# A routing search in six rounds of 31 levels, a last routing without a search, and first loads in another order

## The chip, the cores and the metric

The kernel runs on one core of a Trainium2 chip. The metric is the device time of one execution in microseconds, the median of the runs shown. The core has five engines with a queue each: TensorE (PE, with its weight loads as PEld), VectorE (DVE), ScalarE (ACT), GpSimd (POOL) and SyncE (SP). They meet at semaphores.

## The reference

```python
# 1. gated linear attention, B=4, H=8, S=768, D=48
f = 1 / (1 + exp(-f_logit))
for t in range(S):
    state = f[:, :, t, :, None] * state + einsum('bhd,bhe->bhde', k[:, :, t], v[:, :, t])
    y[:, :, t] = einsum('bhd,bhde->bhe', q[:, :, t], state)
# 2. x: 3072 x 384; softplus layer with 2048 hidden features
h = x @ w_in
x = (maximum(h, 0) + log1p(exp(-abs(h)))) @ w_out
# 3. 8 experts, capacity 384 tokens each; tokens go by the sorted logits
logits = x @ w_gate
for idx in argsort(-logits.flatten()):
    tok, e = idx // 8, idx % 8
    if assigned[tok] < 0 and counts[e] < 384:
        assigned[tok] = e; counts[e] += 1
for e in range(8):
    out[assigned == e] = maximum(x[assigned == e] @ w1[e], 0) @ w2[e]
```

## The kernel before

The attention is cut into 32 units (a pair of heads, half a sequence). Units 0 to 3 come first, in orders written out by hand for each engine (TENSOR_EARLY, SCALAR_EARLY, VECTOR_EARLY): F turns a unit's forget logits by TensorE, lim clamps them on VectorE, log takes their logarithm on ScalarE, Da to Dc are sums of logarithms, Xa to Xc their exponentials, Wa to Wc products with k and q, T, KV, S and Y the attention's own products. SyncE issues the small loads (load_f, load_kq, load_v, two or more DMAs each) in a written order. ScalarE's queue issues three large ones out of its hand-written order: wi (half of w_in, 1.5 MB), woT (w_out transposed, 3 MB, used by the gate product at the end of this stage) and wo (half of w_out). The other units run beside the softplus layer, whose 128 hidden tiles (L1465, L1480) fill the middle of the kernel.

Routing goes expert by expert without a sort. Each of the 8 routings (route, on VectorE) finds the logit above which the next expert is full, by a search over a range of keys: in a round VectorE compares the 24 token columns with TMAX levels at once (the tile above, 24 x TMAX elements, L1196 in the first round and L1192 in later ones), TensorE counts the hits per expert with 24 matmuls (L1567), VectorE makes a flag per level (L1198), TensorE adds the flags (L1570), and VectorE moves the lower end of the range (L1199, L1200, L1190). ROUNDS is 5 and TMAX 63, so 64^5 = 2^30 steps. Then come three more exchanges: sums (L1572, after L1203 to L1215), ties (L1576) and own (L1576 again), and the list of tokens, for which VectorE writes 24 one-hot tiles (L1268) and TensorE multiplies them (L1587). These exchanges are numbered points, j = 0 to 13: counts even, flags odd up to 9, then sums 10, TIES 11, OWN 12, LIST 13. At a point TensorE waits for s_rd, and VectorE goes on when s_rp says that the point is done.

Routing 0 runs beside the last rows of the softplus layer: ROWS_BESIDE says how many row matmuls (L1512) stand after each point. Routing kn+1 runs beside expert kn (beside): UP_DOWN is the order of its 57 TensorE items (9 transposes T, then 24 products U with w1 and 24 products D with w2), and POINT_AT[j] is the item in front of which point j stands. Points 0 and 1 stand near the end (53, 54) of the expert before that one.

After a list, ScalarE writes the token numbers (list_out, which waits until the rows of the expert before last are stored, s_stored), GpSimd gathers the tokens' rows (rows_in) and, from widx, the weights (weights_in); it scatters the results (rows_back) after ScalarE's rows_of has evicted them (s_y). The queue of GpSimd is, for each expert: rows_back, weights_in twice, rows_in.

Of the kernel before, what the change touches and what calls it, by code (L numbers as in the profile page):

```python
# [5 lines left out]
ALU = mybir.AluOpType  # L6
# [7 lines left out]
P = 128  # L14
# [39 lines left out]

NC = N // P
CAP = N // E
ROUNDS = 5
TMAX = 63
KEY_SPAN = 4.0
LAST_STEP = KEY_SPAN / (TMAX + 1) ** ROUNDS  # L60

# [14 lines left out]
    for n in range(KT if kind == "U" else ST)]  # L76


POINT_AT = (53, 54, 11, 12, 16, 17, 22, 23, 27, 28, 33, 37, 40, 47)
UPS_BEFORE_LIST = sum(m == ("U", m[1], KT - 1) for m in UP_DOWN[:POINT_AT[LIST]])  # L80

ROWS_FIRST = (3, 2, 7)
ROWS_BESIDE = [1, 4] * (ROUNDS - 1) + [1, 5, 3, 3]
ROWS_BESIDE += [FT * TT - sum(ROWS_FIRST) - sum(ROWS_BESIDE), 0]


# [6 lines left out]
def order(text):  # L95
# [11 lines left out]


SCALAR_EARLY = order("""
    log0 wi0 Xa0 Xb0 T0 log1 Xc0 Xa1 KV0 Xb1 log2 Xc1 woT0 Xa2 Y0 T1 KV1 Xb2 log3 Xc2 log4 wo0 T2 Xa3 Y1  # L110
    KV2 Xb3 Xc3 Y2 X24 log5 T3 X34 KV3 X44 Y3 X25 X35""")


VECTOR_EARLY = order("""
# [63 lines left out]
def build(nc, q, k, v, f, w_in, w_out, w_outT, w_gate, w1, w2, cst, lmask, out):  # L178
    with ExitStack() as ctx:
# [279 lines left out]
        def _(sp_):  # L459
# [19 lines left out]
            def load_kq(u):  # L479
                if u < 3:  # L480
                    sp_.wait_ge(s_padkq, 2 * u + 2)
                else:
                    wait_products(sp_, u - 3, 7)
                for tile, whole in ((kin, k), (qin, q)):
                    src, hf = half(whole, u)
                    for hd in range(2):
                        sp_.dma_start(tile[64 * hd:64 * hd + D, u % 3, :],
                                      src[hd][:, hf * TOK:(hf + 1) * TOK]).then_inc(s_kq[u % 3], 16)

            def load_v(u):  # L490
                src, hf = half(v, u)
                if u >= 3:
                    sp_.wait_ge(s_Y, 2 * (u - 2))
                sp_.dma_start(vin[:, u % 3, :, :], src[:, hf * TT:(hf + 1) * TT, :]).then_inc(s_v[u % 3], 16)
# [16 lines left out]
            load_kq(0)  # L511
            load_f(1)
            load_v(0)
            load_kq(1)
            for r in range(2):
                sp_.dma_start(leafmask[64 * r:64 * r + CK, :],
                              cst[64 * r:64 * r + CK, P + 64 * r:P + 64 * r + CK]).then_inc(s_masks, 16)
                sp_.dma_start(levmask[64 * r:64 * r + CK, :, :],
                              lmask[64 * r:64 * r + CK, :, HB * r:HB * r + HB]).then_inc(s_masks, 16)
            load_f(2)  # L520
            load_v(1)
            load_kq(2)
            load_v(2)
# [301 lines left out]
        def _(act):  # L825
# [56 lines left out]
            for name, u in SCALAR_EARLY:  # L882
                if name in PARTS:
                    evict(name, u)
                    if (name, u) == ("Y", PAIRS - 1):
                        act.wait_ge(s_yev, 2 * PAIRS)
                        features_out(act, u, 1)
                elif name == "wi":
                    load_wi(nc.scalar, 0)
                elif name == "woT":  # L890
                    act.dma_start(woT, w_outT.rearrange("(k p) f -> p k f", p=P)).then_inc(s_woT, 16)
                elif name == "wo":
                    load_wo(nc.scalar, 0)
                elif name == "log":
                    prep_a(act, u, 1 if early(u) else 0)
                else:
                    prep_a(act, u, {"Xa": 2, "Xb": 3, "Xc": 4, "X2": 2, "X3": 3, "X4": 4}[name])
# [19 lines left out]

            def list_out(kn, slot):

                act.wait_ge(s_rp, kn * POINTS + LIST + 1)  # L920
                if not isinstance(kn, int) or kn:
                    act.wait_ge(s_stored, kn)
                nc.scalar.activation(idx[:, slot, :], ring[:, 2, 288:288 + ST], ACT.Copy, bias=float(N // 2)).then_inc(s_list, 1)
# [6 lines left out]
            def expert(kn):  # L930
                for kk in range(KT):
                    act.wait_ge(s_mT, kn * KT + kk + 1)
                    nc.scalar.activation(xgT[:, kk, :], turned[kk][:, 0:CAP], ACT.Copy).then_inc(s_xgT, 1)  # L933
                if kn:
                    rows_of(kn - 1)
                for ft in range(FT2):
                    if kn < E - 1 and ft == UPS_BEFORE_LIST:
                        list_out(kn + 1, (kn + 1) % 2)
                    act.wait_ge(s_mh, kn * FT2 + ft + 1)
                    nc.scalar.activation(hid[:, ft, :], h_ps[:, ft % 2, 0:CAP], ACT.Relu).then_inc(s_hr, 1)  # L940
                if kn < E - 1 and UPS_BEFORE_LIST == FT2:
                    list_out(kn + 1, (kn + 1) % 2)

            list_out(0, 0)
# [8 lines left out]
        def _(dve):  # L953
# [94 lines left out]
            def note(ins):  # L1048

                ins.then_inc(s_chain, 1)  # L1050
                steps_done[0] += 1
# [102 lines left out]
            link(nc.vector.tensor_scalar(bits[:, 2:3], bits[:, 1:2], -1.0, float(254 << 23), ALU.mult, ALU.add))  # L1154
            link(nc.vector.tensor_scalar(weff[:, :], top[:, :], big_all[:, 2:3], None, ALU.mult))

            def route(kn, slot):

                def chain(ins):
                    link(ins)

                def ready(ins, point):
                    ins.then_inc(s_rd, 1)
                    if (kn, point) == (0, 0):
                        note(nc.vector.tensor_scalar(key[:, :, :], logits[:, :, :], big_all[:, 2:3], None, ALU.mult))
                    dve.wait_ge(s_rp, kn * POINTS + point + 1)

                V = nc.vector  # L1170

# [51 lines left out]
                if not isinstance(kn, int) or kn > 1:  # L1223
# [17 lines left out]
                                            op0=ALU.mult, op1=ALU.add))  # L1241
                chain(V.scalar_tensor_tensor(out=pen[:, :], in0=es[:, :], scalar=-FAR, in1=pen[:, :],
                                             op0=ALU.mult, op1=ALU.add))
                dve.wait_ge(s_rp, kn * POINTS + TIES + 1)

                chain(V.scalar_tensor_tensor(out=sel[:, :], in0=ring[:, 2, 32:32 + NC], scalar=need[:, 0:1],
                                             in1=tie[:, :], op0=ALU.is_le, op1=ALU.mult))
# [5 lines left out]
                                     ALU.add).then_inc(s_rd, 1)  # L1253
                note(V.scalar_tensor_tensor(out=taken[:, :], in0=sel[:, :], scalar=FAR, in1=taken[:, :],
                                            op0=ALU.mult, op1=ALU.add))
                dve.wait_ge(s_rp, kn * POINTS + OWN + 1)

                chain(V.tensor_tensor(pos[:, :], ring[:, 2, 160:160 + NC], tie[:, :], ALU.mult))
                chain(V.tensor_scalar(high[:, :], pos[:, :], float(P), None, ALU.is_gt))
                chain(V.scalar_tensor_tensor(out=high[:, :], in0=pos[:, :], scalar=float(2 * P), in1=high[:, :],  # L1260
                                             op0=ALU.is_gt, op1=ALU.add))
                chain(V.scalar_tensor_tensor(out=low[:, :], in0=high[:, :], scalar=-float(P), in1=pos[:, :],
                                             op0=ALU.mult, op1=ALU.add))
                for m in range(ST):
                    note(V.scalar_tensor_tensor(out=where[:, :, m], in0=high[:, :], scalar=float(m),
                                                in1=tokno[:, :], op0=ALU.is_equal, op1=ALU.mult))
                for c in range(NC):
                    last = V.tensor_scalar(onelow[:, c, :], lowno_b[:, :], low[:, c:c + 1], None, ALU.is_equal)  # L1268
                    if c == NC // 2 - 1:
                        last.then_inc(s_half, 1)  # L1270
                last.then_inc(s_rd, 1)

            route(0, 0)

            for kn in range(1, E):
                route(kn, kn % 2)

        @block.tensor
        def _(pe):
# [155 lines left out]
            def gate_product():  # L1435


                pe.wait_ge(s_woT, 32)
                pe.wait_ge(s_exp, 7 * (PAIRS - 1) + 3)
                wide = F1 // QUARTERS  # L1440
                for kk in range(KT):
                    for j in range(QUARTERS):
                        last = nc.tensor.matmul(x2_ps[j * QC:(j + 1) * QC, 0, 0:wide], wg[:, kk, :],
                                                woT[:, kk, j * wide:(j + 1) * wide], start=(kk == 0), stop=(kk == KT - 1))
                last.then_inc(s_gate, 1)
# [112 lines left out]
            def point(kn, j):  # L1558

                if (kn, j) != (0, LIST):  # L1560
                    pe.wait_ge(s_rd, kn * POINTS + j + 1)
                if j < 2 * ROUNDS:
                    if j % 2 == 0:

# [75 lines left out]
            def beside(kn, par, half):  # L1640


                for m in range(len(UP_DOWN)):
                    for j in range(POINTS):
                        routed = kn + 1 if j >= 2 else kn + 2
                        if POINT_AT[j] == m and routed < E:
                            if j == 2:

                                pe.wait_ge(s_xgT, (kn + 1) * KT)
                            point(routed, j)  # L1650
                    product(kn, par, half, m)
# [53 lines left out]
```

## Time and profile before

| | |
|---|---|
| median of 3 runs | 1035.52 us (1034.26 to 1035.96) |
| the profiled execution | 1032.23 us |
| its span | 1030.4 us |
| granted TensorE clock, mean | 0.98 |
| PE busy | 981.4 us (95%) |
| DVE busy | 542.5 us (53%) |
| ACT busy | 456.6 us (44%) |
| POOL busy | 290.4 us (28%) |

The span goes from the first to the last instruction on the chip, and the device time lies a little around it. Busy is the time in which an engine executes; TensorE's ends are modelled, and its matmuls overlap, so its work is best read from starts. A row of a timeline gives the start, the time covered, the engine and line, what is written and read, how many instructions were merged, and in brackets the idle time before with what ended it. An f32 product of an expert shows as two records, so "x2" is one product.

### The profile page before, as it was taken

Reading aid. Unit: us, or ns where it says so; the run is one execution under the profiler, and the core shown is the slowest. Engines: PE = TensorE matmul, PEld = TensorE weight load, DVE = VectorE, ACT = ScalarE, POOL = GpSimd, SP = SyncE. Lnnn points to the kernel's source line nnn. Section 1 sums busy time; section 2 is a strip of 40 time slices with the busy share of each in tenths; the row PEclk is TensorE's granted clock in tenths of the full one; section 3 lists DMA queues with packets and bytes.
Section 4 is the critical chain, followed back from the end, with each engine's and each line's share of the span. In section 5 each row is a group of like instructions: output and inputs, shape, how many; then the busy total and the mean of one; then the engine's idle time right before and its main releaser. Section 6 shows DMA issues by size and latency. Waiting matters only on the chain.

```text
span 1030.4 us, 23297 instructions
## 1 busy us (share of the span) xinstructions
PE 981.4 (95%) x9422; PEld 593.6 (58%) x9422; DVE 542.5 (53%) x1442; ACT 456.6 (44%) x1078; POOL 290.4 (28%) x282
## 2 busy tenths in 40 slices
PE   6779999999999999999999999997999999999996
PEld 4646655565566566656556555554565565565553
DVE  5665454554454455445445422366756757757600
ACT  5556566657657666666666635401111111111120
POOL 1155223433343243343335300001113022122221
PEclk9789999999999999999999999998999999999998
DMA  6761211211211211211210000004314314223220
GB/s 185 218 194 32 58 32 46 65 31 39 73 31 36 70 36 31 63 50 30 61 51 14 30 13 24 1 16 154 131 40 161 130 48 153 110 76 146 82 111 24
DMA packets 51307, 74.47 MB, mean 72 GB/s; under 512 B 27008, under 2 KB 45568, under 8 KB 48768
## 3 DMA queue, kind: packets, MB, share of 16 engines
q1 hardware_dynamic: 43504, 31.98, 11.0%
q0 software_dynamic: 5376, 34.61, 9.2%
q10 hardware_dynamic: 2320, 6.40, 1.8%
q8 instruction: 75, 1.23, 0.5%
q14 instruction: 32, 0.26, 0.1%
HBM read 58.80 MB, written 9.44 MB: 66 GB/s over the span
## 4 chain that ended last, share of the span: by engine, by line
PE 86%; DVE 8%; issue 2%; DMA 2%; ACT 1%; SPq 1%; POOL 1%; DVEq 0%; POOLq 0%; ACTq 0%
PE banks L1465 24%; PE banks L1480 23%; PE banks L1613 10%; PE banks L1623 7%; PE banks L1392 3%; PE banks L1567 3%; PE banks L1512 3%; DVE work L1268 3%; PE banks L1412 2%; PE banks L1387 2%; PE banks L1429 2%; PE banks L1636 2%; PE banks L1370 1%; PE banks L1357 1%; PE banks L1602 1%
## 5 line engine op out<-in xcount | busy, mean ns | idle before, releaser
L1465 PE MATMUL banks<-xT,wi 128*128 128x384 f32 x768 | 274.1, 495 | 2.5 <-DVE g L1026 1.4
L1480 PE MATMUL banks<-wo,g 128*128 128x392 f32 x672 | 245.4, 501 | 0.0
L718 POOL TENSOR_TENSOR work<-work 128x384 f32<-128x384 f32 x112 | 131.8, 1198 | 246.3 <-ACT work L634 235.5
L1465 PEld LDWEIGHTS banks<-xT,wi 128*128 128x128 f32 x768 | 140.4, 190 | 96.4 <-DVE work L1026 5.9
L1480 PEld LDWEIGHTS banks<-wo,g 128*128 128x128 f32 x672 | 121.2, 190 | 74.0
L831 ACT ACTIVATE sp<-banks 128x384 f32<-128x384 f32 x128 | 62.7, 490 | 202.1 <-PE banks L1465 202.1
L1613 PE MATMUL banks<-work 128*128 128x384 f32 x384 | 144.6, 507 | 0.4 <-ACT work L933 0.2
L1026 DVE SCALAR_TENSOR_TENSOR g<-banks,sp 128x384 f32<-128x384 f32 x112 | 62.1, 554 | 144.9 <-ACT sp L835 144.9
L724 POOL TENSOR_TENSOR work<-work 128x384 f32<-128x384 f32 x84 | 84.6, 1021 | 126.1 <-ACT work L641 126.1
L1623 PE MATMUL banks<-work 128*128 128x384 f32 x336 | 118.3, 491 | 0.0
L940 ACT ACTIVATE work<-banks 128x384 f32<-128x384 f32 x64 | 31.4, 490 | 170.6 <-PE banks L1613 170.6
L583 DVE TENSOR_TENSOR work<-work 128x384 f32<-128x384 f32 x140 | 86.5, 651 | 0.0
L1613 PEld LDWEIGHTS banks<-work 128*128 128x128 f32 x384 | 66.7, 191 | 33.8 <-issue 2.5
L1623 PEld LDWEIGHTS banks<-work 128*128 128x128 f32 x336 | 62.3, 190 | 40.1
L833 ACT ACTIVATE sp<-sp 128x384 f32<-128x384 f32 x128 | 66.9, 523 | 4.0
L835 ACT ACTIVATE sp<-sp 128x384 f32<-128x384 f32 x128 | 66.9, 523 | 4.1
L605 DVE TENSOR_TENSOR_SCAN work<-chunkstart,work 128x384 f32<-128x384 f32 x28 | 28.4, 1014 | 61.4 <-ACT work L692 61.4
L991 DVE TENSOR_TENSOR_SCAN work<-work 112x336 f32<-112x336 f32 x32 | 40.4, 1262 | 34.6 <-ACT work L864 34.5
L791 POOL DMA_INDIRECT work<-in_w,widx x16 | 15.8, 987 | 150.7 <-DVE widx L1225 148.3
L1192 DVE SCALAR_TENSOR_TENSOR work<-con,lo,weff 128x1512 bf16<-128x1512 f32 x32 | 57.4, 1794 | 1.1
L634 ACT ACTIVATE work<-work 128x384 f32<-128x384 f32 x112 | 51.7, 508 | 5.3 <-DVE work L583 5.3
L1017 DVE COPY_PREDICATED work<-levmask,banks 128x96 f32<-128x96 uint32 x192 | 50.5, 263 | 6.6
(172 smaller groups left out, 1020.3 us busy)
## 6 DMA issues: line engine op xcount, KB each, us to landing
work<-in_f SPq DMA_DIRECT2D x64, 72.0 KB, 2.1
work<-in_k SPq DMA_DIRECT2D x64, 72.0 KB, 2.0
work<-in_q SPq DMA_DIRECT2D x64, 72.0 KB, 2.0
work<-in_v SPq DMA_DIRECT2D x32, 144.0 KB, 2.2
x_rows<-x2s SPq DMA_DIRECT2D x7, 576.0 KB, 3.3
xT<-work SPq DMA_DIRECT2D x94, 36.0 KB, 1.9
work<-in_w_outT ACTq DMA_DIRECT2D x1, 3072.0 KB, 12.9
wi<-in_w_in ACTq DMA_DIRECT2D x1, 1536.0 KB, 8.7
```

Source lines behind the costliest of these rows:

```text
L583: nc.vector.tensor_tensor(by_group(diff[:, m % 3, :], n), view, view[:, :, ref:ref + 1].broadcast_to([P, TOK // n, n]), ALU.subtract).then ...
L718: ops.tensor_tensor(dst[rows, z, :], src[rows, s, :], expo[rows, (7 * u + e) % EXPO, :], ALU.mult).then_inc(done, 1)
L724: ops.tensor_tensor(lev[rows, z, j, :].rearrange(halves, h=2, n=n), halves_of(s, n)[rows], expo[rows, (7 * u + j + 3) % EXPO, :].rearrange ...
L831: nc.scalar.activation(sp[:, m, :], h_ps[:, m, 0:TOK], ACT.Abs).then_inc(s_abs, 1)
L833: nc.scalar.activation(sp[:, m, :], sp[:, m, :], ACT.Exp, scale=-1.0).then_inc(s_ex, 1)
L835: nc.scalar.activation(sp[:, m, :], sp[:, m, :], ACT.Ln, bias=1.0).then_inc(s_ln, 1)
L1026: nc.vector.scalar_tensor_tensor(out=g_last[:, ft, :] if late else g[:, n % 4, :], in0=h_ps[:, n % 2, 0:TOK], scalar=0.0, in1=sp[:, n % 2, :],
L1192: ready(V.scalar_tensor_tensor(out=above, in0=tried, scalar=floor, in1=of_all, op0=ALU.add, op1=ALU.is_le), 2 * r)
L1465: last = nc.tensor.matmul(h_ps[:, n % 2, 0:TOK], wi[:, kk, ft * P:(ft + 1) * P], xT[:, t % 2, kk, :], start=(kk == 0), stop=(kk == KT - 1))
L1480: last = nc.tensor.matmul(x2_ps[:, m, 0:OW], g[:, n % 4, m * P:(m + 1) * P], wo[:, ft, :], start=(ft == 0), stop=(ft == FT - 1))
L1613: last = nc.tensor.matmul(h_ps[:, a % 2, 0:CAP], w1_sb[:, par, n, a * P:(a + 1) * P], xgT[:, n, :], start=(n == 0), stop=(n == KT - 1))
L1623: last = nc.tensor.matmul(x2_ps[:, n, 0:DM], hid[:, a, n * P:(n + 1) * P], w2_sb[:, par, a, :], start=(a == 0), stop=(a == FT2 - 1))
```

## The change

The search gets ROUNDS = 6 and TMAX = 31, again 32^6 = 2^30 steps. There are two more points (TIES 13, OWN 14, LIST 15), and POINT_AT and ROWS_BESIDE are set anew: three products or rows after a flag instead of four. The last routing (kn = 7) is a function of its own, route_last: the one expert with room gets all tokens that nobody took, so only the points OWN and LIST are left, at items 16 and 30 of expert 6. The loads of the first stage change places: SyncE issues load_f(2) ahead of load_kq(1) and the masks; ScalarE issues wi after Xc0, woT in three pieces, and wo after KV2.

```diff
-ROUNDS = 5
-TMAX = 63
+ROUNDS = 6
+TMAX = 31
...
-POINT_AT = (53, 54, 11, 12, 16, 17, 22, 23, 27, 28, 33, 37, 40, 47)
-UPS_BEFORE_LIST = sum(m == ("U", m[1], KT - 1) for m in UP_DOWN[:POINT_AT[LIST]])
+POINT_AT = (53, 54, 11, 12, 15, 16, 19, 20, 23, 24, 27, 28, 32, 36, 39, 46)
+
+LAST_POINT_AT = {OWN: 16, LIST: 30}
+def ups_before_list(kn):
+    at = LAST_POINT_AT[LIST] if kn + 1 == E - 1 else POINT_AT[LIST]
+    return sum(m == ("U", m[1], KT - 1) for m in UP_DOWN[:at])
+
+def point_number(kn, j):
+    return kn * POINTS + (sorted(LAST_POINT_AT).index(j) if kn == E - 1 else j) + 1
...
-ROWS_BESIDE = [1, 4] * (ROUNDS - 1) + [1, 5, 3, 3]
+ROWS_BESIDE = [1, 3] * (ROUNDS - 1) + [1, 5, 3, 3]
...
 SCALAR_EARLY = order("""
-    log0 wi0 Xa0 Xb0 T0 log1 Xc0 Xa1 KV0 Xb1 log2 Xc1 woT0 Xa2 Y0 T1 KV1 Xb2 log3 Xc2 log4 wo0 T2 Xa3 Y1
-    KV2 Xb3 Xc3 Y2 X24 log5 T3 X34 KV3 X44 Y3 X25 X35""")
+    log0 Xa0 Xb0 T0 log1 Xc0 wi0 Xa1 KV0 Xb1 log2 Xc1 woT0 Xa2 Y0 T1 KV1 woT1 Xb2 log3 Xc2 log4 woT2 T2 Xa3
+    Y1 KV2 wo0 Xb3 Xc3 Y2 T3 X24 log5 KV3 X34 X44 Y3 X25 X35""")
...
             load_v(0)
+            load_f(2)
             load_kq(1)
...
-            load_f(2)
             load_v(1)
...
-                    act.dma_start(woT, w_outT.rearrange("(k p) f -> p k f", p=P)).then_inc(s_woT, 16)
+                    act.dma_start(woT[:, u, :], w_outT.rearrange("(k p) f -> p k f", p=P)[:, u, :]).then_inc(s_woT, 16)
...
-                act.wait_ge(s_rp, kn * POINTS + LIST + 1)
+                act.wait_ge(s_rp, point_number(kn, LIST))
...
+            def route_last(kn, slot):
+                V = nc.vector
+                link(V.scalar_tensor_tensor(out=u8[:, :], in0=pen[:, :], scalar=0.0, in1=rev, op0=ALU.is_ge,
+                                            op1=ALU.mult))
+                link(V.tensor_reduce(full[:, :], u8[:, :], AX.X, ALU.max))
+                dve.wait_ge(s_y, kn)
+                V.tensor_scalar(widx[:, slot:slot + 1], full[:, :], -float(P), wrow, ALU.mult,
+                                ALU.add).then_inc(s_star, 1)
+                link(V.tensor_scalar(high[:, :], taken[:, :], 0.0, None, ALU.is_equal))
+                link(V.scalar_tensor_tensor(out=tie[:, :], in0=asg[:, :], scalar=full[:, 0:1], in1=high[:, :],
+                                            op0=ALU.is_equal, op1=ALU.max))
+                V.tensor_tensor_scan(run[:, 1:NC + 1], ones[:, 0:NC], tie[:, :], 0.0, ALU.mult,
+                                     ALU.add).then_inc(s_rd, 1)
+                dve.wait_ge(s_rp, point_number(kn, OWN))
+                list_of_own()
 
             route(0, 0)
-
-            for kn in range(1, E):
+            for kn in range(1, E - 1):
                 route(kn, kn % 2)
+            route_last(E - 1, (E - 1) % 2)
...
-                        if POINT_AT[j] == m and routed < E:
+                        at = POINT_AT[j] if routed < E - 1 else LAST_POINT_AT.get(j)
+                        if routed < E and at == m:
```

list_of_own is the end of route as it was (L1258 to L1271), from the positions to the 24 one-hot tiles.

## Rows read from the trace of the kernel before

**Rows 1.** The page, part 1: busy time, share of the span, instructions
```profile
PE 981.4 (95%) x9422; PEld 593.6 (58%) x9422; DVE 542.5 (53%) x1442; ACT 456.6 (44%) x1078; POOL 290.4 (28%) x282
```

**Rows 2.** Timeline of the start: TensorE, VectorE, both load queues; a DMA row
```profile
16.95 0.82 PE L1303 MATMUL banks<-ident,work 112*128 112x112 f32 x3 [3.94 <-DMA work<-in_f]
...
31.32 0.27 PE L1387 MATMUL banks<-work 48*64 48x64 f32 x2 [1.51 <-issue]
...
37.05 0.66 PE L1429 MATMUL banks<-work 64*48 64x64 f32 x17 [1.57 <-issue]
...
24.70 0.50 DVE L591 TENSOR_SCALAR sp<-banks 128x336 f32<-128x336 f32 x1
...
10.61 1.05 SPq L476 DMA_DIRECT2D work<-in_f  x2
...
15.91 0.89 SPq L476 DMA_DIRECT2D work<-in_f  x2
...
6.12 0.41 ACTq L450 DMA_DIRECT2D wi<-in_w_in  x1
...
wi<-in_w_in ACTq DMA_DIRECT2D x1, 1536.0 KB, 8.7
```

**Rows 3.** Timeline of TensorE in expert 1 (start, duration, what)
```profile
746.91 0.92 PE L1567 MATMUL banks<-work,best_wide 128*128 128x63 bf16 x24
747.67 0.89 PE L1623 MATMUL banks<-work 128*128 128x384 f32 x2
...
753.14 0.92 PE L1567 MATMUL banks<-work,best_wide 128*128 128x63 bf16 x24
...
757.56 0.92 PE L1567 MATMUL banks<-work,best_wide 128*128 128x63 bf16 x24
...
768.27 0.19 PE L1570 MATMUL banks<-flag,ones_b 128*128 128x63 bf16 x1
...
771.91 0.18 PE L1572 MATMUL banks<-ones_b,sums 128*128 128x1 bf16 x1
...
782.14 0.76 PE L1587 MATMUL banks<-where,work 128*128 128x3 f16 x24 [0.62 <-DVE work L1268]
782.76 0.89 PE L1613 MATMUL banks<-work 128*128 128x384 f32 x2
783.49 3.39 PE L1623 MATMUL banks<-work 128*128 128x384 f32 x10
786.72 0.92 PE L1567 MATMUL banks<-work,best_wide 128*128 128x63 bf16 x24
```

**Rows 4.** Timeline of VectorE in the same stretch
```profile
744.24 0.36 DVE L1179 TENSOR_TENSOR best_wide<-con,bstar 128x192 bf16<-128x192 f32 x1
744.63 1.73 DVE L1196 TENSOR_TENSOR work<-weff,con 128x1512 bf16<-128x1512 f32 x1
...
755.62 1.79 DVE L1192 SCALAR_TENSOR_TENSOR work<-con,lo,weff 128x1512 bf16<-128x1512 f32 x1
```

**Rows 5.** Timeline of TensorE: routing 0, then the end of routing 6 and the last expert
```profile
669.27 0.92 PE L1567 MATMUL banks<-work,best_wide 128*128 128x63 bf16 x24
...
691.97 0.18 PE L1572 MATMUL banks<-ones_b,sums 128*128 128x1 bf16 x1
...
941.46 0.76 PE L1587 MATMUL banks<-where,work 128*128 128x3 f16 x24 [0.62 <-DVE work L1268]
...
988.48 1.20 PE L1602 MATMUL banks<-ident,work 128*128 128x128 f32 x9
```

**Rows 6.** Timeline of ScalarE and GpSimd while expert 6 begins
```profile
951.32 1.15 ACT L928 ACTIVATE work<-banks 128x1152 f32<-128x1152 f32 x1
...
955.91 1.40 POOL L801 DMA_INDIRECT out<-work,idx  x1 [0.30 <-issue]
```

**Rows 7.** Stretches of 3 us: busy by engine, granted clock (PEclk), DMA
```profile
core 0: us, PE busy (x) PEld busy (x) DVE busy (x) ACT busy (x) POOL busy (x), PEclk, DMA share, GB/s
...
702.00:705.00 3.00, 0.02 (x1) 0.00 (x0) 2.83 (x7) 0.17 (x1) 1.12 (x2) 0.63 0.01 5
705.00:708.00 3.00, 1.90 (x27) 1.77 (x28) 1.05 (x3) 0.00 (x0) 2.39 (x3) 0.50 0.46 132
708.00:711.00 3.00, 2.15 (x10) 1.17 (x8) 2.20 (x4) 0.70 (x2) 0.90 (x1) 0.50 0.74 205
```

More of the change, by code:

```diff
@@ L936, in expert @@
                 for ft in range(FT2):
-                    if kn < E - 1 and ft == UPS_BEFORE_LIST:
+                    if kn < E - 1 and ft == ups_before_list(kn):
                         list_out(kn + 1, (kn + 1) % 2)
@@ L940, in expert @@
                     nc.scalar.activation(hid[:, ft, :], h_ps[:, ft % 2, 0:CAP], ACT.Relu).then_inc(s_hr, 1)
-                if kn < E - 1 and UPS_BEFORE_LIST == FT2:
+                if kn < E - 1 and ups_before_list(kn) == FT2:
                     list_out(kn + 1, (kn + 1) % 2)
@@ L1155, in _, with list_of_own @@
             link(nc.vector.tensor_scalar(weff[:, :], top[:, :], big_all[:, 2:3], None, ALU.mult))
+            def list_of_own():
+                V = nc.vector
+                link(V.tensor_tensor(pos[:, :], ring[:, 2, 160:160 + NC], tie[:, :], ALU.mult))
+                link(V.tensor_scalar(high[:, :], pos[:, :], float(P), None, ALU.is_gt))
+                link(V.scalar_tensor_tensor(out=high[:, :], in0=pos[:, :], scalar=float(2 * P), in1=high[:, :],
+                                             op0=ALU.is_gt, op1=ALU.add))
+                link(V.scalar_tensor_tensor(out=low[:, :], in0=high[:, :], scalar=-float(P), in1=pos[:, :],
+                                             op0=ALU.mult, op1=ALU.add))
+                for m in range(ST):
+                    note(V.scalar_tensor_tensor(out=where[:, :, m], in0=high[:, :], scalar=float(m),
+                                                in1=tokno[:, :], op0=ALU.is_equal, op1=ALU.mult))
+                for c in range(NC):
+                    last = V.tensor_scalar(onelow[:, c, :], lowno_b[:, :], low[:, c:c + 1], None, ALU.is_equal)
+                    if c == NC // 2 - 1:
+                        last.then_inc(s_half, 1)
+                last.then_inc(s_rd, 1)
             def route(kn, slot):
@@ L1167, in ready @@
                         note(nc.vector.tensor_scalar(key[:, :, :], logits[:, :, :], big_all[:, 2:3], None, ALU.mult))
-                    dve.wait_ge(s_rp, kn * POINTS + point + 1)
+                    dve.wait_ge(s_rp, point_number(kn, point))
                 V = nc.vector
@@ L1243, in route @@
                                              op0=ALU.mult, op1=ALU.add))
-                dve.wait_ge(s_rp, kn * POINTS + TIES + 1)
+                dve.wait_ge(s_rp, point_number(kn, TIES))
                 chain(V.scalar_tensor_tensor(out=sel[:, :], in0=ring[:, 2, 32:32 + NC], scalar=need[:, 0:1],
@@ L1255, in route @@
                                             op0=ALU.mult, op1=ALU.add))
[L1256 to L1270, printed above, removed]
@@ L1271, in route @@
-                last.then_inc(s_rd, 1)
+                dve.wait_ge(s_rp, point_number(kn, OWN))
+                list_of_own()
+            def route_last(kn, slot):
+                V = nc.vector
+                link(V.scalar_tensor_tensor(out=u8[:, :], in0=pen[:, :], scalar=0.0, in1=rev, op0=ALU.is_ge,
[9 more added lines that the diff above has]
+                                     ALU.add).then_inc(s_rd, 1)
+                dve.wait_ge(s_rp, point_number(kn, OWN))
+                list_of_own()
@@ L1435, in gate_product @@
             def gate_product():
-                pe.wait_ge(s_woT, 32)
+                pe.wait_ge(s_woT, 16 * (KT + 1))
                 pe.wait_ge(s_exp, 7 * (PAIRS - 1) + 3)
@@ L1560, in point @@
                 if (kn, j) != (0, LIST):
-                    pe.wait_ge(s_rd, kn * POINTS + j + 1)
+                    pe.wait_ge(s_rd, point_number(kn, j))
                 if j < 2 * ROUNDS:
```

## Prediction

> **What bounds the kernel now.** I read the page first, then the waits of TensorE, then the timelines of the two stretches that the diff touches. TensorE is busy for 95% of the span [rows 1], so an edit pays only where it takes work from TensorE, or where TensorE stands still. At the start it does: 3.94 us in front of the transposes of unit 2's logits, because their load (fin, L476) has not landed, and twice about 1.5 us with no releaser [rows 2]. In the routing stretch hardly any idle is shown, so I took the start times of one whole expert apart [rows 3]: from its first count matmul to the next expert's it is 39.81 us (746.91 to 786.72).
>
> Prices from [rows 3]. A count point (24 matmuls, L1567) holds TensorE for 0.76 us (746.91 to 747.67), 31.7 ns each. A product is two records: the first after a bf16 group takes 0.73 us (782.76 to 783.49), each of the five after it (786.72 - 783.49) / 5 = 0.647. A flag matmul takes 0.03, so a flag stands 0.76 + 0.73 = 1.49 us behind its count. In a round TensorE's own work is 0.76 + 0.73 + 0.03 + 0.73 + 3 x 0.647 = 4.19 us. VectorE's chain is longer: the flag matmul starts at 753.14 + 1.49 = 754.63, the comparison "above" at 755.62 (0.99 later), it takes 1.79, and TensorE counts 0.15 after it, at 757.56 [rows 3, 4]: 1.49 + 0.99 + 1.79 + 0.15 = 4.42, the measured round. So VectorE's chain sets it, with 0.2 us of stall.
>
> **The search in 6 rounds of 31.** The comparison shrinks from 1512 to 744 elements. From the 192-element operation (0.36 us) to the 1512-element one (1.73) the slope is 1.038 ns an element [rows 4], so 744 elements take 0.36 + 552 x 0.00104 = 0.93 us, and 0.99 in the form with two operations (1.79 against 1.73). A count matmul with 31 columns is not in the trace. Its bounds are 31.7 ns (63 columns) and 25.8 ns (3 columns: 24 list matmuls from 782.14 to 782.76, [rows 3]). I take 26, the near end: of the 31.7 ns the 63 columns are 26.3 at the full 2.4 GHz, which leaves 5.4; 31 columns with the same 5.4 are 18.3, under the floor of the 3-column group. A count point is then 0.62 us.
> The Trainium skill (TensorE: Matmul & The Clock Gate, "Wait — 56ns, not 53.3ns?") says that matmuls never start less than about 25 ns apart, however few their columns; the 25.8 ns agree, and by it a point would be 0.60 instead of 0.62.
> With three products after the flag instead of four, a round is 0.62 + 0.73 + 0.03 + 0.73 + 2 x 0.647 = 3.40 us on TensorE, and 1.35 + 0.92 + 0.99 + 0.15 = 3.41 on VectorE (0.92: the 0.99 less about 0.02 to 0.03 for each of three operations that drop from 63 to 31 columns). The two meet.
> One expert from its first count: the second count at 6.09 (753.14 - 746.91 = 6.23, less 0.14). Four rounds of 3.40 give 19.69, the last flag 21.04. From there to sums VectorE needed 3.64 us (768.27 to 771.91), now 3.57. That lay beside five products (3.3 us) and now lies beside four (2.65 us): a stall of 0.9 us where there was 0.3. Sums at 24.61. From sums to the list 10.23 us as before (771.91 to 782.14; VectorE sets its end, TensorE idles 0.62 in front of it): 34.84, against 35.23. After the list 0.62 + 0.73 + 6 x 0.647 = 5.23, one product more than before: a period of 40.07 us, **0.26 longer**. The sixth round costs what the shorter comparison saves, as the products that hid the tail were taken to hide the sixth round.
> Added up: routing 0 takes 22.70 us from first count to sums (669.27 to 691.97, [rows 5]); now five rounds of 3.45 (a product there is 0.66), 1.36 and 3.57 are 22.18: -0.5, kept, since it ends in the last rows' copy, store and gather. Expert 0 +0.4 (0.65 for the product moved behind the list, 0.24 back before it), experts 1 to 4 +1.0, expert 5 up to its list -0.4. The search alone: **+0.5**.
>
> **The last routing.** It loses counts, flags, sums and ties; its own and list points stand at products 16 and 30. From the list point before it (941.46) to the transposes of the last expert (988.48) it is 47.0 us now [rows 5]. Left are 59 products x 0.647 = 38.2, the transposes 1.4 (the 6.23 above less flag, count and five products), two list points 1.24 and three first products 0.25: 41.1. **-5.9 us**, if nothing new is waited for. What could be: the own point needs VectorE, which waits for s_y 7. ScalarE gives it after 951.32 + 1.15 [rows 6], and four operations of 0.2 us follow, 953.4. The transposes began at 941.46 + 4.58 + 3.64 = 949.7, and product 16 comes 1.4 + 4.5 us behind, 955.6: hidden by 2 us. The list point comes 14 products (9.1 us) behind the own point; the chain between them was 0.62 longer than seven products, 5.3 us: hidden, and that stall goes. ScalarE's list_out waits for s_stored 7, expert 5's rows in DRAM. Their last scatter is issued by 955.91 + 1.40 = 957.3 [rows 6], the list is at 964.8: covered unless storing takes 7 us. Behind list_out stand the ReLUs, for which TensorE would wait at once. The weights of expert 7 and their place in GpSimd's queue come earlier; no row waits for them.
>
> **The loads at the start.** load_f(2) is issued at 6.0 instead of 10.61, and the first half of w_in by ScalarE at about 13.2 (behind Xc0) instead of 6.12 [rows 2]. So the transposes of unit 2 start at 16.95 - 3.94 = 13.0. What is late next: load_f(3), issued at 15.91 in both. The half of w_in takes 8.7 us, 13.2 to about 22, right across it. load_f(2) had that load beside it and took 16.95 - 10.61 = 6.3 us; by that f(3) is there at 22.2. VectorE clamps it 0.9 later, 23.1, where it did so at 24.70 [rows 2]: of 3.94 us 1.6 are kept. Bounds: nothing (f(3) or f(4) taking 8 us), and all 3.94. The two pauses with no releaser end at 31.32 and 37.05, beside the loads of w_out^T and w_out; the first will again have a piece of w_out^T beside it, the second perhaps none: I take 0.8, between 0 and 3.0. The start: **-2.4 us**, between 0 and -7. kq(1) and the masks go 0.9 us later into the queue, into a time without a bulk load, and cost nothing.
> The Trainium skill (DMA: Bandwidth & Descriptors, "Queues, rings and completion order") says that a DMA engine serves the queue rows in turns, a packet at a time. That is a way in which SP's small loads get stuck beside ScalarE's bulk load; the 6.3 us agree, and by it w_in's new place delays f(3), the second rival below.
>
> **Sum.** +0.5 - 5.9 - 2.4 = -7.8 us. The profiled execution took 1032.23 us (1.8 around its span), so 1024.4 for its like. The median of the runs shown is 1035.52, 3.3 above it; the same difference gives **1027.7 us**. The measurement tells 0.2% (2.1 us) from no change.
>
> **Rivals.**
> 1. The forecast, with its own range 1024.5 to 1030.0. Chance 0.55.
> 2. The wait only moves: f(3), f(4) and kq(2) land behind w_in, and nothing of the start is kept: -5.4, 1030.1. For it: the 6.3 us. Against: VectorE is 2 us from needing f(3). 0.18.
> 3. The start gives all: 3.94, and both pauses go (3.0): -12.3, 1023.2. For it: the bulk loads are cut in pieces. Against: the same bytes fall into a shorter time. 0.13.
> 4. The count matmul does not shrink with its columns: 0.14 us on both chains in 6 rounds of 7 routings, +5.9: -1.9, 1033.6. Against it the 3-column group. 0.08.
> 5. Slower: the stalls of 0.9 us before sums and 0.6 before the list let TensorE's clock fall in each expert. It fell to 0.5 after TensorE had worked 0.02 of the 3 us from 702 [rows 7], and stayed there for two such rows, 6 us at half speed, which cost 3. In six experts that is +18: 1045.7. It decides from the third expert on. Against: 0.9 us is no such pause, and the clock held through stalls of 0.6. 0.04.
> The last 0.02 lie on either side. Range 1022.5 to 1033.0; faster 0.89, same 0.07, slower 0.04.
>
> **What would show it.** Counts: 24 in 0.62 us. "above" at 0.99. Rounds of 3.4, flag to sums 3.57 with 0.9 idle before L1572, periods of 40.1. From the list of routing 6 to the last transposes 41.1. Unit 2's transposes at 13.0 without a wait, unit 3's behind a wait of about 3 us. The prediction is wrong if a period is far from 40.1 (the count's price or the tail chain), if TensorE waits at the own or list point of the last routing, or if the first hidden product starts outside 55 to 62 us.

## The result and the profile after

| | before | after |
|---|---|---|
| median, first comparison | 1034.89 us (4 runs) | 1025.2 us (4 runs, 1023.7 to 1027.29) |
| ratio | | 0.9907, 95% interval 0.9886 to 0.9928 |
| a second comparison | 1035.58 us (11 runs) | 1026.87 us (6 runs), ratio 0.9922, 0.9899 to 0.9945 |
| profiled execution, its span | 1032.23, 1030.4 us | 1024.56, 1022.8 us |

The change makes the kernel 8 to 10 us faster. The forecast was 7.8 us. It lies inside both intervals (7.4 to 11.8 us and 5.7 to 10.5 us), and the spans of the two profiled executions differ by 7.6. The parts did not come as forecast, though. First the page of the changed kernel, its part 1; it answers to [rows 1].

```profile
PE 971.8 (95%) x9468; PEld 588.2 (58%) x9468; DVE 502.9 (49%) x1421; ACT 456.6 (45%) x1078; POOL 286.0 (28%) x282
```

VectorE loses 40 us of work, and that alone shortens nothing. Next the timeline of TensorE in expert 1 of the changed kernel, which answers to [rows 3]: L1599 is the count, L1602 the flag, L1604 sums, L1619 the list.

```profile
746.18 0.76 PE L1599 MATMUL banks<-work,best_wide 128*128 128x31 bf16 x24
746.79 0.89 PE L1655 MATMUL banks<-work 128*128 128x384 f32 x2
747.51 0.18 PE L1602 MATMUL banks<-flag,ones_b 128*128 128x31 bf16 x1
747.54 2.18 PE L1655 MATMUL banks<-work 128*128 128x384 f32 x6
749.56 1.15 PE L1634 MATMUL banks<-ident,work 128*128 128x128 f32 x9
...
752.09 0.76 PE L1599 MATMUL banks<-work,best_wide 128*128 128x31 bf16 x24
...
755.49 0.76 PE L1599 MATMUL banks<-work,best_wide 128*128 128x31 bf16 x24
...
766.99 0.18 PE L1602 MATMUL banks<-flag,ones_b 128*128 128x31 bf16 x1
...
770.54 0.18 PE L1604 MATMUL banks<-ones_b,sums 128*128 128x1 bf16 x1 [0.69 <-DVE sums L1243]
...
780.77 0.76 PE L1619 MATMUL banks<-where,work 128*128 128x3 f16 x24 [0.62 <-DVE work L1180]
...
785.99 0.76 PE L1599 MATMUL banks<-work,best_wide 128*128 128x31 bf16 x24
```

A count group holds TensorE for 0.61 us (746.18 to 746.79; forecast 0.62). A round is 3.40 us (752.09 to 755.49; forecast 3.40). Flag to sums takes 3.55 (forecast 3.57), and in front of sums stands the new idle, 0.69 in the row (forecast 0.9). The row counts from the modelled end of the product before it. By start times, as the forecast counted, it is 3.55 less 0.03 for the flag and 2.67 for four products, 0.85. The period is 39.81 us (746.18 to 785.99), exactly that of before and not 40.07. VectorE's timeline has the comparison at the forecast 0.99, with 744 elements:

```profile
754.35 0.99 DVE L1220 SCALAR_TENSOR_TENSOR work<-con,lo,weff 128x744 bf16<-128x744 f32 x1
```

Now TensorE at the end of the routing stretch of the changed kernel, which answers to [rows 5]. From the list of routing 6 (940.04) to the last expert's transposes (980.87) it is 40.8 us, where it was 47.0. Neither the own point (L1608) nor the list point of the last routing has an idle in brackets.

```profile
940.04 0.76 PE L1619 MATMUL banks<-where,work 128*128 128x3 f16 x24 [0.62 <-DVE work L1180]
...
953.59 0.18 PE L1608 MATMUL banks<-tie,upto_b 128*128 128x24 bf16 x1
...
962.76 0.75 PE L1619 MATMUL banks<-where,work 128*128 128x3 f16 x24
...
980.87 1.15 PE L1634 MATMUL banks<-ident,work 128*128 128x128 f32 x9
```

Last the start of the changed kernel, against [rows 2]: rows of TensorE, of ScalarE's queue and of VectorE. The 3.94 us in front of unit 2 (now 13.23) are gone, and 5.06 us stand in front of unit 3 (23.19, later than the 22.48 of before). Of the two pauses the first is gone and the second is not. The half of w_in is issued at 12.36, and VectorE clamps unit 3's logits at 24.05.

```profile
13.23 0.51 PE L1335 MATMUL banks<-ident,work 112*128 112x112 f32 x3
...
23.19 0.82 PE L1335 MATMUL banks<-ident,work 112*128 112x112 f32 x3 [5.06 <-DMA work<-in_f]
...
36.86 0.48 PE L1461 MATMUL banks<-work 64*48 64x64 f32 x17 [1.48 <-issue]
...
59.69 2.17 PE L1497 MATMUL banks<-xT,wi 128*128 128x384 f32 x6
...
12.36 0.41 ACTq L460 DMA_DIRECT2D wi<-in_w_in  x1
...
24.05 0.51 DVE L601 TENSOR_SCALAR sp<-banks 128x336 f32<-128x336 f32 x1 [3.67 <-PE banks L1335]
```

The first hidden product starts at 59.69 instead of 61.73. So this pair of profiles shows 2.0 us at the start and 6.2 at the end. The stretch between them became 0.6 us longer.

### The profile page after: what moved, and what is told of

The parts are those of the page before. It is cut to its first block, busy times and chain, and to the rows that moved or that the text cites. A ratio compares the mean times of both kernels' runs of the same rounds, so it can differ in the third digit from the quotient of the medians.

```text
span 1022.8 us, 23371 instructions
## 1 busy us (share of the span) xinstructions
PE 971.8 (95%) x9468; PEld 588.2 (58%) x9468; DVE 502.9 (49%) x1421; ACT 456.6 (45%) x1078; POOL 286.0 (28%) x282
## 3 DMA queue, kind: packets, MB, share of 16 engines
q8 instruction: 75, 1.23, 0.5%
## 4 chain that ended last, share of the span: by engine, by line
PE 87%; DVE 6%; DMA 1%; ACT 1%; SPq 1%; issue 1%; POOL 0%; POOLq 0%; ACTq 0%; DVEq 0%
PE banks L1497 24%; PE banks L1512 23%; PE banks L1645 11%; PE banks L1655 9%; PE banks L1424 3%; PE banks L1544 3%; PE banks L1599 2%; DVE work L1180 2%; PE banks L1444 2%; PE banks L1461 2%; PE banks L1419 2%; PE banks L1668 2%; PE banks L1402 2%; PE banks L1389 1%; PE banks L1634 1%
## 5 line engine op out<-in xcount | busy, mean ns | idle before, releaser
L801 POOL DMA_INDIRECT work<-in_w,widx x16 | 15.8, 986 | 134.9 <-DVE widx L1253 129.2
L811 POOL DMA_INDIRECT out<-work,idx x24 | 27.1, 1129 | 86.4 <-ACT work L938 57.6
```

## The experiments

Twelve runs follow, ten of new kernels and one more of each of the two old ones. Each has one profile. The table cuts the profiles into stretches, all read from start times of TensorE: (a) start of the first hidden product; (b) first count to the second list group of routing 0; (c) from there to the list of routing 1; (d) mean of the five list-to-list periods after it; (e) list of routing 6 to the transposes of the last expert. The column "clock back" is the time from the second list group of routing 0, where (c) begins, until TensorE's granted clock is back from 0.5 to 1.0, read from windows of 1 us. Between (a) and the first count it is 607.4 to 607.6 us in before, after and the three parts, and from the last transposes to the end 41.9.

| kernel | a | b | c | clock back | d | e | ratio (95%) |
|---|---|---|---|---|---|---|---|
| before | 61.73 | 32.29 | 40.78 | 11.5 | 39.82 | 47.02 | |
| before_again | 62.96 | 32.30 | 40.82 | 11.5 | 39.93 | 47.12 | 0.9988 (0.9974 to 1.0001) |
| loads_only | 62.72 | 32.29 | 42.35 | 14.6 | 39.86 | 47.20 | 0.9992 (0.9981 to 1.0002) |
| w_in_alone | 63.27 | 32.29 | 40.98 | 11.4 | 39.93 | 47.23 | 0.9994 (0.9983 to 1.0006) |
| search_only | 62.12 | 31.39 | 42.80 | 15.7 | 39.82 | 47.61 | 1.0003 (0.9991 to 1.0014) |
| last_only | 63.18 | 32.30 | 42.00 | 13.6 | 39.86 | 40.41 | 0.9916 (0.9903 to 0.993) |
| after | 59.69 | 31.39 | 42.42 | 14.9 | 39.82 | 40.83 | 0.9907 (0.9886 to 0.9928) |
| after_again | 58.85 | 31.39 | 42.29 | 14.6 | 39.81 | 40.82 | 0.9922 (0.9899 to 0.9945) |
| wi_old_place | 58.18 | 31.39 | 42.79 | 15.6 | 39.82 | 40.83 | 0.9898 (0.9883 to 0.9913) |
| wi_behind_unit2 | 58.59 | 31.39 | 42.38 | 14.8 | 39.81 | 40.82 | 0.9896 (0.9874 to 0.9919) |
| kept_warm | 60.88 | 31.40 | 42.88 | 15.9 | 39.82 | 40.83 | 0.9904 (0.989 to 0.9919) |
| product_back | 62.09 | 31.39 | 41.64 | 12.7 | 39.22 | 40.43 | 0.9888 (0.9862 to 0.9913) |
| best1 | 59.46 | 31.38 | 42.86 | 15.8 | 39.18 | 40.50 | 0.9874 (0.985 to 0.9898) |
| best2 | 58.48 | 31.39 | 39.74 | 4.2 | 39.25 | 40.36 | 0.9852 (0.9837 to 0.9866) |

**The three parts alone.** loads_only is the kernel before with the diff's edits to SCALAR_EARLY, woT and load_f(2).

```diff
-    log0 wi0 Xa0 Xb0 T0 log1 Xc0 Xa1 KV0 Xb1 log2 Xc1 woT0 ...
+    log0 Xa0 Xb0 T0 log1 Xc0 wi0 Xa1 KV0 Xb1 log2 Xc1 woT0 ...
...
             load_v(0)
+            load_f(2)
             load_kq(1)
```

> The kernel before with the new order of the first loads alone. Theory A (what the trace of the changed kernel shows): TensorE's first hidden product starts 2.0 us earlier (61.7 to about 59.7), the wait for unit 2's logits is gone, one of about 5 us for unit 3's is in its place, and one of the two pauses without a releaser is gone; the end comes 2 us earlier, ratio 0.998. Theory B (the start pays for all of the 9.7 us by which the medians differ beyond the late stretches): 4 us earlier, 0.996. Rival C: the gain at the start hangs on the other edits: no change, 1.000.

Ratio 0.9992: at most 2 us, and no change is inside the interval. The wait for unit 3 is 5.4 us in it, and its first hidden product starts at 62.72, a microsecond later than in the first profile of the kernel before. Theory B (4 us) is out; 2 us (A) is at the edge of the interval, and C (no gain) is not excluded.

search_only is the kernel before with the constants of the search:

```diff
-ROUNDS = 5
-TMAX = 63
+ROUNDS = 6
+TMAX = 31
...
-POINT_AT = (53, 54, 11, 12, 16, 17, 22, 23, 27, 28, 33, 37, 40, 47)
+POINT_AT = (53, 54, 11, 12, 15, 16, 19, 20, 23, 24, 27, 28, 32, 36, 39, 46)
...
-ROWS_BESIDE = [1, 4] * (ROUNDS - 1) + [1, 5, 3, 3]
+ROWS_BESIDE = [1, 3] * (ROUNDS - 1) + [1, 5, 3, 3]
```

> The kernel before with 6 rounds of 31, the new points and the new rows beside routing 0, the last routing still a full search. By the sum on record, corrected by what the changed kernel shows: expert periods of 39.81 us as before, routing 0 from first count to sums 21.8 instead of 22.7, so about -0.5 to -1 us, ratio 0.9992. By the prediction as it stood (+0.26 a period): +0.5 us, 1.0005. Rival (the search was the gain): -4 us or more, 0.996.

Ratio 1.0003 (-0.9 to +1.4 us): 6 rounds of 31 are worth nothing that can be told from zero. In the trace (b) gains 0.9 us, (d) nothing, (e) loses 0.6 for the product moved behind the list, and (c) is 2.0 longer than in the kernel before.

last_only has the changed kernel's last routing, with the old search and the old loads:

```diff
-            for kn in range(1, E):
+            for kn in range(1, E - 1):
                 route(kn, kn % 2)
+            route_last(E - 1, (E - 1) % 2)
```

> The kernel before with the last routing without a search, still 5 rounds of 63 for the others and the old loads. From the list of routing 6 to the last expert's transposes 41.0 us instead of 47.0, no wait at its own or list point; the whole 5.9 us earlier, ratio 0.9943. Rival (the stretch is made up by waits for weights or rows): 2 us or less, 0.998.

Ratio 0.9916, which is 7.2 to 10 us, and in its trace (e) is 6.6 shorter than in the kernel before. This part carries the result. The three ratios multiply to 0.9911, between the two measured for the whole change, so the parts add up. The gain expected of last_only, 5.9 us, lies below its interval, though. That the times give it some 2 us more than its stretch (e) stays open. Its profiled execution, 1028.35 us, is the longest of its five runs, and the one with the lowest mean clock (0.974, the others 0.980 to 0.982).

**What holds up the start.** wi_old_place is the changed kernel with the half of w_in issued where it was:

```diff
-    log0 Xa0 Xb0 T0 log1 Xc0 wi0 Xa1
+    log0 wi0 Xa0 Xb0 T0 log1 Xc0 Xa1
```

> The changed kernel with the half of w_in issued at its old place (about 6.1 us), load_f(2) still ahead of load_kq(1). Theory A (w_in beside f(3) and f(4) is what holds unit 3 up): unit 3's logits are there without a wait, the wait of VectorE for q of unit 1 comes back (about 2 us), f(2) lands 3 to 5 us after its issue at 6.1, and the first hidden product starts at 58 to 59, 1 to 2 us earlier than in the changed kernel. Rival (f(3) is late for another reason, such as its own place in SyncE's queue): unit 3 still waits 3 us or more and the first hidden product stays at 59.7.

Unit 2's logits are turned at 12.90, unit 3's at 19.40 without a wait, and the wait of VectorE for q of unit 1 is there. The first hidden product starts at 58.18. All this is as theory A has it. Here are the rows of TensorE and VectorE:

```profile
12.90 0.51 PE L1335 MATMUL banks<-ident,work 112*128 112x112 f32 x3
...
19.40 0.51 PE L1335 MATMUL banks<-ident,work 112*128 112x112 f32 x3
...
16.07 1.50 DVE L728 TENSOR_TENSOR work<-work 112x384 f32<-112x384 f32 x3 [2.53 <-DMA work<-in_q]
```

w_in_alone is the other half: the kernel before with only w_in moved behind Xc0, load_f(2) staying at its old place in SyncE's queue.

```diff
-    log0 wi0 Xa0 Xb0 T0 log1 Xc0 Xa1
+    log0 Xa0 Xb0 T0 log1 Xc0 wi0 Xa1
```

> The kernel before with one edit: the half of w_in issued behind Xc0 instead of ahead of Xa0; load_f(2) stays behind load_kq(1) and the masks. If w_in beside it was what held f(2) up, and its own place in SyncE's queue did nothing: unit 2's transposes start within 0.5 us of 13.3 although their load is issued at 10.6, unit 3's wait 3 to 5 us as in the changed kernel, first hidden product between 59 and 63 as with the whole new order. If load_f(2)'s place was needed: a wait of 2 us or more for unit 2 remains.

```profile
13.98 0.51 PE L1303 MATMUL banks<-ident,work 112*128 112x112 f32 x3
...
23.01 0.82 PE L1303 MATMUL banks<-ident,work 112*128 112x112 f32 x3 [4.13 <-DMA work<-in_f]
...
10.44 1.06 SPq L476 DMA_DIRECT2D work<-in_f  x2
```

These rows of TensorE and SyncE's queue show a load issued at 10.44 whose transposes start at 13.98 without a wait. In [rows 2] a load issued at 10.61, with w_in in flight, held them until 16.95. So either edit alone takes the wait for unit 2 away: it needs both the late place in the queue and the bulk load beside it. But w_in's move puts 4 to 5 us in front of unit 3, and load_f(2)'s does not. The rest of the expectation was missed by little: the transposes of unit 2 start 0.7 us from 13.3, not within 0.5, and the first hidden product starts at 63.27, just outside 59 to 63.

wi_behind_unit2 puts w_in behind Xa2, when f(3) has landed, and each later bulk load one place on.

```diff
-    log0 Xa0 Xb0 T0 log1 Xc0 wi0 Xa1 KV0 Xb1 log2 Xc1 woT0 Xa2 Y0 T1 KV1 woT1 ...
+    log0 Xa0 Xb0 T0 log1 Xc0 Xa1 KV0 Xb1 log2 Xc1 Xa2 wi0 Y0 T1 KV1 woT0 ...
```

> The changed kernel with the half of w_in issued only after Xa2, so behind the landing of f(3), and the later bulk loads each one place later. Theory A (the bulk load takes the place of the wait): TensorE turns unit 3's logits at about 18.2 instead of 23.2, without a wait, and the first hidden product starts 3 to 5 us earlier than 59.7; ratio to the kernel before about 0.987. Rival B (the pauses and the waits later in the first stage take it back, since the same bytes lie in a shorter time): it starts within 1 us of 59.7.

Unit 3's transposes start at 18.97 without a wait, 4.2 us earlier than in the changed kernel, but the first hidden product only 1.1 earlier (58.59). Part of it went into the pauses with no releaser; these lines are from its waits in the first 62 us (total, times, longest):

```profile
PE banks L1461 <- issue: 2.7, 1, 2.7
PE banks L1419 <- issue: 2.3, 1, 2.3
```

They are 5.0 us together, where the changed kernel has one of 1.5. That is far from theory A (3 to 5 us earlier) and 0.1 us outside what rival B allowed, so B is nearer: what left one place came back for the most part at another. That the bulk loads cause these pauses was not shown; no run took the loads away.

**What hides the tail of a routing.** product_back gives sums its fifth product again:

```diff
-POINT_AT = (53, 54, 11, 12, 15, 16, 19, 20, 23, 24, 27, 28, 32, 36, 39, 46)
+POINT_AT = (53, 54, 11, 12, 15, 16, 19, 20, 23, 24, 27, 28, 33, 37, 40, 47)
```

> The changed kernel with one product moved from behind the list point to in front of sums (points 13, 14, 15 at items 33, 37, 40 and 47 as before the change). If the stall in front of sums is VectorE's tail chain, uncovered for lack of a product: the idle of 0.69 in front of sums goes, a period is 39.81 - 0.65 = 39.16 us, the whole 3.9 us earlier in six experts, ratio to the kernel before about 0.987. Rival: the gather of the next expert's tokens, which now has 8.0 us from the list to the transposes instead of 8.6, ends late and takes it back: period stays above 39.5, with idle in front of the transposes.

Periods fall to 39.22 us on average; the timeline of TensorE in one of them:

```profile
768.05 0.18 PE L1602 MATMUL banks<-flag,ones_b 128*128 128x31 bf16 x1
...
771.60 0.18 PE L1604 MATMUL banks<-ones_b,sums 128*128 128x1 bf16 x1
...
781.83 0.76 PE L1619 MATMUL banks<-where,work 128*128 128x3 f16 x24 [0.62 <-DVE work L1180]
...
786.40 0.76 PE L1599 MATMUL banks<-work,best_wide 128*128 128x31 bf16 x24
```

Flag to sums is the same 3.55 us as in the changed kernel, now without an idle, and from the list to the next count it is 4.57 instead of 5.22. Beside the changed kernel in the same comparison (0.9922) its ratio is 0.9888, 3.5 us less, where 3.9 were expected. The intervals overlap, and the stretches decide it: five periods of 0.6 us less and 0.4 in (e). The gather's rival did not come true.

**Does a fallen clock cost at the entry of expert 0?** kept_warm adds matmuls that nobody reads, behind routing 0's list and behind routing 1's first flag:

```diff
+                for i in range(count):
+                    nc.tensor.matmul(ring[:, 0, 128:256], ones_b[:, :], ones_b[:, :], start=True, stop=True)
...
+            keep_busy(48)
             point(1, 0)
             point(1, 1)
+            keep_busy(30)
```

> The changed kernel with 48 added matmuls of 128 columns behind routing 0's list and 30 behind routing 1's first flag, into a part of a PSUM bank that nobody reads; the result is the same. If the fall of the clock at the entry of expert 0 costs what the rows say (count, nine transposes and the first products at half speed for some 9 us, of which half is work): granted clock near 1.0 from 699 to 714, the nine transposes in three groups of 0.4 instead of 0.9, from the last list matmul of routing 0 to the second count 13.1 down to about 11, the end 2 us earlier, ratio to the kernel before about 0.990. If the gather and its three landings set that stretch and not TensorE: 0.5 us or less.

(c) is 42.88 us, not shorter. The windows of the entry say why (granted clock third from the end):

```profile
705.00:708.00 3.00, 2.09 (x27) 1.61 (x24) 1.11 (x2) 0.00 (x0) 2.39 (x3) 1.00 0.47 128
708.00:711.00 3.00, 1.67 (x5) 1.00 (x6) 0.00 (x0) 1.25 (x3) 0.21 (x1) 0.65 0.82 263
711.00:714.00 3.00, 3.00 (x29) 1.91 (x28) 0.20 (x1) 0.00 (x0) 0.00 (x0) 0.50 0.75 313
```

The clock stayed up until 708. TensorE then stood still for 0.7 and 1.3 us for gathered rows, and the clock fell and was back only 15.9 us after the list, later than in any other profile. So this run did not take the low clock out of the stretch; it moved it.

**Both, and all together.** best1 is wi_behind_unit2 with product_back.

> Both of the two others of this call together. If they are independent, their gains add: some 7 us below the changed kernel, near 1018 us, ratio to the kernel before about 0.983.

Ratio 0.9874: periods 39.18, but only part of the sum (1021.51 us, not 1018). best2 is the changed kernel with w_in at its old place, product_back's points and kept_warm's matmuls.

> The changed kernel with w_in at its old place, the product moved back in front of sums, and the added matmuls: gains of 1.5, 4 and 2 us if they add, a ratio to the kernel before of about 0.984; if the added matmuls do nothing, 0.986.

Ratio 0.9852, median 1018.39 us: the fastest kernel here, 0.55% below the changed one. Its (c) is 39.74, with TensorE's clock at 1.0 in every window from 702 on; it had fallen to 0.64 in the one before (699 to 702), under the added matmuls. Here the six first transposes came in one go and the waits were 0.4 us. So a clock that is up is worth some 2.5 us in (c), in one execution.

The column "clock back" says the same of all fourteen profiles, old search and new: back at 4.2 us, (c) is 39.7; at 11.4 to 11.5, 40.8 to 41.0; at 12.7, 41.6; at 13.6, 42.0; at 14.6 to 14.9, 42.3 to 42.4; at 15.6 to 15.9, 42.8 to 42.9. Below are the windows in which it comes back, in the kernel before (list at 701.56) and then in the changed one (list at 698.54). A mean of 0.66 over 3 us is half speed up to 713.0 and full speed behind it, one of 0.60 half speed up to 713.4.

```profile
711.00:714.00 3.00, 3.00 (x25) 1.87 (x26) 0.00 (x0) 0.55 (x2) 0.00 (x0) 0.66 0.88 365
```

```profile
708.00:711.00 3.00, 2.75 (x6) 1.51 (x7) 0.00 (x0) 1.26 (x3) 0.00 (x0) 0.50 0.84 336
711.00:714.00 3.00, 3.00 (x30) 1.77 (x29) 0.40 (x2) 0.19 (x1) 0.00 (x0) 0.60 0.36 152
```

**How much one execution says.**

> The kernel before against itself: ratio 1.000 within 0.002. Its profile tells how far the first hidden product (61.7 in the first one) and the stretch from routing 0's list to routing 1's (40.8) move from one execution to the next: theory: the first profile was a lucky one in that stretch, by 1.2 to 1.6 us, as three kernels with the same code there show 42.0 and 42.4; rival: the first one is the rule and it is 40.8 again.

My theory, that the first profile was a lucky one in (c), was wrong: (c) is 40.82 again. Nor is 40.8 the rule, as the rival had it. With the same search and the same code in this stretch, three profiles show 40.8 to 41.0 and two 42.0 and 42.4, as the clock is back at 11.5 us or at 13.6 and 14.6.

The first hidden product of this run is at 62.96, 1.2 us later than in the first profile. With the old loads (a) is 61.73, 62.96, 62.12 and 63.18, mean 62.5; with the new ones 59.69, 58.85, 62.72, 62.09 and 60.88, mean 60.9. That is a gain of about 1.6 us, but single profiles scatter by up to 3.9 us, so these nine do not tell it from nothing. Here too the clock takes part. In these nine it is at half speed for 20 to 34 us before the first hidden product, and with the new loads (a) goes with it: 58.85 at 20.5 us, 59.69 and 60.88 at 23.9, 62.72 at 27.3, 62.09 at 30.7. Which of the two sets the other was not tested. Over whole runs it is alike: of the 55 runs of the kernel before, the longest (1038.27 us) has the lowest mean clock, 0.972, and the one with the highest, 0.985, took 1032.47 us.

> The changed kernel again, five rounds beside the kernel before. Its one profile lies 7.6 us below that of the kernel before, its medians 9.7 below. If the profile's difference is the true one: ratio 0.9925; if the medians' is: 0.9907.

It is 0.9922, near the profile's figure, though the intervals of the two ratios overlap and neither figure is excluded.

## Why the prediction was right

**The last routing** was forecast at -5.9 us, and 6.2 is what the two profiles show, with nothing waited for. The chains were as read: widx at 950.75 right behind ScalarE's eviction, the stores of expert 5 back before 958.3, the list at 962.8. The last 0.3 are the transposes, which start without delay (below).

**The search** was forecast at +0.5, and its ratio of 1.0003 agrees (-0.9 to +1.4 us). Its prices hold to 0.02 us: count point, comparison, round, tail chain. The count matmul at 31 columns starts 25 ns after the one before it, so its price was that of the 3-column group, as chosen. The rule of the Trainium skill (TensorE: Matmul & The Clock Gate, "Wait — 56ns, not 53.3ns?"), that starts are never less than about 25 ns apart, is borne out by the 0.61 us for 24.

Three of its steps missed. The first is the period, which was to be 40.07 and is 39.81: I carried over 2.12 and 1.23 us for the stretch into and through the transposes, and they are 2.02 and 1.16. That is 0.17 of the 0.26; the rest is in rounds of 3.38 to 3.40 us and a tail of 3.55. Before, the gather of these rows ended just as TensorE needed them: GpSimd's second gather took 1.83 us beside a comparison of 1.73, and takes 1.04 beside one of 0.93. Here are that gather before and after:

```profile
745.36 1.83 POOL L781 DMA_INDIRECT work<-x_rows,idx  x1 [0.31 <-issue]
```

```profile
743.97 1.04 POOL L791 DMA_INDIRECT work<-x_rows,idx  x1 [0.30 <-issue]
```

That a comparison beside it stretches the gather shows in each expert: the second gather takes 1.82 to 1.84 us in last_only, with the long comparison, 1.02 to 1.04 in search_only, with the short one, and 0.95 behind the last list of the kernel before, with none. Where there is a comparison, the gather ends 0.82 to 0.84 us after it. The first gather starts 0.5 us ahead of the comparison and takes 0.95 either way. That the shorter gather is what freed the transposes is argued from the times; no run varied it alone.

The second is routing 0, which gained 0.9 and not 0.5: its rounds took 3.38 us where I had 3.45, since my 0.66 for a product there held some of the old stall, and products start 0.65 apart.

The third is that this gain was not kept, where I said it would be. GpSimd's first gather waits for the last rows' store, and this store landed 2.8 to 3.2 us after its issue in five profiles with the old search, and 4.0 to 5.0 in nine with the new one. So in the first pair of profiles the gather was issued 34.3 us after the first count before the change and 34.6 after it, although the rows were ready 0.9 earlier. Why the store lands later stays open: in both it is issued 5.3 us behind the first load of w1. Nor does the late store account for all of (c), which is 40.8 to 42.4 with the old search and, best2 apart, 41.6 to 42.9 with the new one. What (c) follows in all profiles is the low clock at the entry of expert 0. The forecast had seen it in [rows 7] and left it as it was, but it is no constant: (c) goes with the moment at which it is back (11.5 us after the list in the kernel before, 14.9 in the changed one). In loads_only and after_again it is back at 14.6 in both, and (c) is 42.35 and 42.29, though the first gather was issued 1.7 and 3.8 us after the list.

**The start** was forecast at -2.4, and it is about -1.6 by the means of the profiles and -2.0 to +0.2 by loads_only, so no gain there is shown. The mis-sized term is the wait for f(3): by the 6.3 us of [rows 2] I had it at 22.2, but TensorE got it at 23.19 and VectorE could clamp it at 24.05 (before: 24.70), so 0.65 us were kept there where I had 1.6. The first piece of w_out^T, issued at 18.19, lay beside f(3) as well as w_in, and no run parts the two. I had also picked the wrong pause: in the first profile the first of them went, and the second stayed. By loads_only the second rival, that the wait only moves and nothing is kept, is at least as near to what happened as the forecast was.

So the mechanism held in its largest term, and the sum of -7.8 came out near the mark in part by luck, because misses cancelled: by the two profiles the five periods came 1.3 us better than forecast and routing 0 0.4 better, and (c) came 1.9 worse. The fifth rival is refuted: once the clock was back at 713.4, it stayed at 1.0 through the 0.69 and 0.62 us of stall of all six experts (24 counts start within 0.61 us in each of their later count points).

## What to carry to other kernels

When a loop is cut into more and smaller rounds, ask what covers the serial tail behind it: the work placed beside the new round was taken from beside the tail, and moving one product back was worth more (3.5 us) than the whole new search (nothing). Before a stretch with a low clock is carried over into a sum, look in a second execution whether the clock comes back at the same time: here it came back between 11.4 and 15.9 us after the list in all profiles but one, and (c) moved with it by 2 us. A round that needs the answer of a search that is already determined is the better target: leaving it out paid in full, since every wait that it had hidden could be checked against a row beforehand. And of a load moved ahead, look for the bulk load that caused its wait, and for who stands beside that one next.

## What the runs showed of the hardware

Matmuls on 128 x 128 weights (bf16, f16 in the list) start 31.7 ns apart with 63 columns, 25 with 31 and 25.8 with 3: 31 columns cost no more than 3. A small load (72 KB) of SyncE's queue lands 2.0 to 2.5 us after its issue when no bulk load is in flight, and 5.2 to 8.1 us after it beside the half of w_in (1.5 MB, issued at 12.36) and the first 1 MB of w_out^T (issued at 18.19): f(3) and f(4) in the changed kernel. That is in line with the Trainium skill (DMA: Bandwidth & Descriptors, "Queues, rings and completion order"), by which an engine serves the queue rows a packet at a time. An indirect DMA that GpSimd begins while VectorE runs the comparison ends 0.82 to 0.87 us after that comparison, behind every list but routing 0's in the kernel before, the changed one, last_only, search_only and product_back; one begun ahead of it takes 0.94 to 0.99 us, as without a comparison. And in kept_warm TensorE's clock, at 1.0 beside matmuls that nobody reads, fell to 0.65 and then 0.50 once the engine had stood still for 0.7 and 1.3 us on gathered rows.
